# Opening of a fused recurrence and two MLPs: the triangular inverses dealt out anew over two engines, and the attention stages in another order

**Profile.** How to read it: one execution, slowest core, us unless ns; L and a number is a source line. 1 busy time by engine, 2 the same in 40 slices (tenths; PEclk the granted TensorE clock), 3 DMA queues, 4 the chain that set the end, 5 groups by cost and what they waited for, 6 DMA issues and landing times.

```text
span 1531.1 us, 37390 instructions
## 1 busy us (share of the span) xinstructions
PE 1388.8 (91%) x16320; PEld 1195.3 (78%) x16320; DVE 782.5 (51%) x1137; ACT 486.1 (32%) x861; POOL 397.7 (26%) x731
## 2 busy tenths in 40 slices
PE   3187879899898989999979999999999999999999
PEld 2176757777777877778767899899899998899898
DVE  7836637767767677554565543333333333333333
ACT  1032334444544544455554312121121212121111
POOL 0525447548448356440010101010010101010000
PEclk9996689999999989999999999999999999999999
DMA  5545554764754846542533301001010101000011
GB/s 145 120 107 123 140 135 103 177 159 113 194 139 119 198 115 149 140 123 68 159 116 120 126 6 38 1 1 38 1 39 0 39 1 38 1 1 1 1 48 56
DMA packets 143718, 130.06 MB, mean 85 GB/s; under 512 B 98628, under 2 KB 113988, under 8 KB 142532
## 3 DMA queue, kind: packets, MB, share of 16 engines
q1 hardware_dynamic: 111364, 92.93, 23.2%
q10 hardware_dynamic: 32192, 34.74, 8.6%
HBM read 107.19 MB, written 20.45 MB: 83 GB/s over the span
## 4 chain that ended last, share of the span: by engine, by line
PE 72%; DVE 11%; issue 5%; DMA 4%; POOL 4%; ACT 3%; SPq 2%; ACTq 0%; DVEq 0%; POOLq 0%
PE bank L739 31%; PE bank L747 21%; PE bank L779 6%; DVE CI L845 2%; POOL LU L1287 2%; PE bank L783 2%; POOL PROD L1285 2%; PE bank L573 1%; PE bank L711 1%; PE bank L560 1%; DMA LN<-blocks_scratch 1%; PE bank L716 1%; DVE KBT L856 1%; PE bank L676 1%; ACT GH L1182 1%
## 5 line engine op out<-in xcount | busy, mean ns | idle before, releaser
L747 PE MATMUL bank<-UC,HH 128*128 128x320 f32 x1536 | 345.6, 309 | 1.4 <-DVE X L1029 1.4
L1241 ACT ACTIVATE HH<-bank 128x512 fp32r<-128x512 f32 x192 | 114.1, 598 | 523.6 <-PE bank L739 523.6
L739 PE MATMUL bank<-XC_hi,UC 128*128 128x512 f32 x768 | 270.4, 392 | 1.2 <-DVE HL L1054 1.2
L1054 DVE SCALAR_TENSOR_TENSOR HL<-bank,HH 128x512 fp32r<-128x512 f32 x192 | 132.0, 691 | 254.6 <-ACT HH L1241 254.4
L747 PEld LDWEIGHTS bank<-UC,HH 128*128 128x128 f32 x1536 | 258.6, 188 | 3.8 <-DVE X L1029 1.8
L747 PE MATMUL bank<-UC,HL 128*128 128x320 f32 x768 | 237.0, 309 | 0.0
L1303 POOL TENSOR_TENSOR UC<-RAWC,UC 128x2816 fp32r<-128x2816 f32 x8 | 50.1, 6258 | 657.8 <-ACT UC L1209 657.8
L1033 DVE SCALAR_TENSOR_TENSOR X<-bank,P,X 128x320 f32<-128x320 f32 x168 | 92.5, 551 | 171.5 <-PE bank L747 171.5
L739 PEld LDWEIGHTS bank<-XC_hi,UC 128*128 128x128 f32 x768 | 144.1, 188 | 32.5 <-DVE HL L1054 1.5
L739 PE MATMUL bank<-XB_hi,U1B 128*128 128x512 f32 x384 | 148.8, 428 | 22.7 <-DVE XB_lo L937 15.3
L1287 POOL TENSOR_TENSOR LU<-LU,PROD 128x30 f32<-128x30 f32 (+4 forms) x330 | 161.1, 488 | 25.8
(11 more groups left out here) (112 smaller groups left out, 2571.4 us busy)
## 6 DMA issues: line engine op xcount, KB each, us to landing
U1R<-in_wb ACTq DMA_DIRECT2D x46, 384.0 KB, 3.3
U2R<-in_wb ACTq DMA_DIRECT2D x46, 320.0 KB, 3.8
RAWC<-in_wc SPq DMA_DIRECT2D x8, 1408.0 KB, 6.2
KBT<-in_kb SPq DMA_DIRECT2D x24, 416.0 KB
RV<-in_rv SPq DMA_DIRECT2D x12, 832.0 KB
VU<-in_vn SPq DMA_DIRECT2D x12, 640.0 KB
LN<-blocks_scratch SPq DMA_DIRECT2D x24, 256.0 KB, 4.0
CT<-in_w SPq DMA_DIRECT2D x24, 211.2 KB
```

What stands on the lines that cost most here:

```text
L739: t = pe.matmul(bank[i][:, :], lhs, rhs, start=n == 0, stop=n == len(pairs) - 1)
L747: t = pe.matmul(bank[i][:, 0:DM], g[:, f, cols], wt, start=f == 0 and n == 0, stop=f == n_f - 1 and n == 2)
L1054: dve.scalar_tensor_tensor(out=HL[step % 2][:, f, :], in0=bank[i][:, :], scalar=0.0, in1=HH[step % 2][:, f, :].bitcast(F32), op0=ALU.max, ...
L1241: act.activation(HH[step % 2][:, f, :], bank[i][:, :], ACT.Relu).then_inc(hh_c, 1)
```

**Starting point.**

| | before |
|---|---|
| time, median of 3 | 1529.98 us (1528.24 to 1530.09) |
| profiled execution, its own time | 1532.89 us |
| its span | 1531.1 us |
| PE busy | 1388.8 us, 91% |
| DVE busy | 782.5 us, 51% |
| ACT busy | 486.1 us, 32% |
| POOL busy | 397.7 us, 26% |
| mean granted TensorE clock | 0.967 |

**Task.**

```python
for t in range(S):
    y[:, :, t] = np.einsum('bhd,bhde->bhe', rt, state)
    Sa = np.einsum('bhde,bhe->bhd', state, at)
    state_decay = state * wt[:, :, None, :] - np.einsum('bhd,bhe->bhde', Sa, bt)
    state = state_decay + np.einsum('bhd,bhe->bhde', vt, kt)
...
r = np.maximum(x @ w_in, 0.0)
x = (r * r) @ w_out
...
for e in range(E):
    out += p[:, e:e + 1] * (np.maximum(x @ w1[e], 0.0) @ w2[e])
```

**Change tried.**

- Stage 0 is now inverted on GpSimd and stage 1 on VectorE (`LN1`, `LU1`, `LT1`); stage 2 is again GpSimd's, with lanes of its own (`LN2`). In VectorE's code `own` and `invert` are what they were, for j = 1 on the new tiles. Stage 2 is prepared before any corner.
- The attention parts of TensorE's banks grow from 4 to 7 until stage 2 begins (`narrow`), and a function `warm` issues small matmuls (26 in all) that nothing reads, after the first inverse is turned.
- Stage 2 is written out (`third_stage`), with 10 pieces; its inverse for stage 3 is started after `scores(3, 1)`, and stage 3's parts of the order are spread anew.
- In the stages from 3 on, the preparation of the second half x = 1 comes later: its `scan` stands behind `attend`, not behind `split_x`.
- The splits of x for the second MLP (`split_xs`, `first_unit`) stand elsewhere, and GpSimd's low part of a weight unit is written in 8 parts.

```diff
--- before.py
+++ after.py
...
+    def narrow(self, count):
+        self.at = 0
+        self.count = count
...
-        first = ExitStack()
-        LN0 = sb(first, "LN0", [128, HALF, HALF])
-        LU0 = sb(first, "LU0", [128, HALF // 2, HALF])
-        LT0 = sb(first, "LT0", [128, HALF, HALF // 2])
-        PROD0 = sb(first, "PROD0", [128, 128])
-        first.close()
+        second = ExitStack()
+        LN1 = sb(second, "LN1", [128, HALF, HALF])
+        LU1 = sb(second, "LU1", [128, HALF // 2, HALF])
+        LT1 = sb(second, "LT1", [128, HALF, HALF // 2])
+        PROD1 = sb(second, "PROD1", [128, 128])
+        LN2 = sb(second, "LN2", [128, HALF, HALF])
+        second.close()
...
+        UNIT_PARTS = 8
...
             def begin():
                 for x in range(2):
                     load_decays(0, x)
                     load_keys(0, x)
-                for x in range(2):
-                    load_decays(1, x)
+                for j in range(1, 3):
+                    for x in range(2):
+                        load_decays(j, x)
                 scan(0, 0)
                 reciprocal(0, 0, 0)
                 reciprocal(0, 0, 1)
@@ -304,126 +314,179 @@
                 scan(1, 0)
                 reciprocal(1, 0, 0)
                 scores(0, 1)
+                load_keys(1, 1)
                 save_blocks(0)
                 lanes(0)
-                load_keys(1, 1)
                 load_last(0)
+                own(0)
+                all_parts(0)
                 reciprocal(1, 0, 1)
                 scale(1, 0)
                 turn_kb(1, 0)
                 scan(1, 1)
                 reciprocal(1, 1, 0)
                 scores(1, 0)
+                load_keys(2, 0)
                 reciprocal(1, 1, 1)
                 scale(1, 1)
                 turn_kb(1, 1)
+                scan(2, 0)
+                reciprocal(2, 0, 0)
                 scores(1, 1)
+                load_keys(2, 1)
                 save_blocks(1)
                 lanes(1)
-                for x in range(2):
-                    load_decays(2, x)
-                    load_keys(2, x)
-                own(0)
-                all_parts(0)
-                own(1)
-                all_parts(1)
-                save(0)
-                bring(0)
+                load_last(1)
                 for g in range(2):
                     load_raw(g)
-                scan(2, 0)
-                reciprocal(2, 0, 0)
                 reciprocal(2, 0, 1)
                 scale(2, 0)
-                corner_first(0)
                 turn_kb(2, 0)
-                corner_last(0)
                 scan(2, 1)
                 reciprocal(2, 1, 0)
                 scores(2, 0)
+                reciprocal(2, 1, 1)
+                scale(2, 1)
+                turn_kb(2, 1)
+                own(1)
+                invert(1, 0)
+                scores(2, 1)
+                save_blocks(2)
+                lanes(2)
+                for part in range(1, len(CHUNKS_INV)):
+                    invert(1, part)
+                for x in range(2):
+                    load_keys(3, x)
+                save(0)
+                bring(0)
+                own(2)
+                all_parts(2)
+                warm(14)
+                corner_first(0)
+                warm(4)
+                corner_last(0)
                 right_sides(0, 0)
-                reciprocal(2, 1, 1)
-                load_last(1)
+                warm(4)
                 solve(0, 0)
-                scale(2, 1)
+                warm(4)
                 update(0, 0)
-                turn_kb(2, 1)
                 attend(0, 0)
                 save(1)
-                scores(2, 1)
+                warm(4)
+                output(0, 0)
                 bring(1)
-                output(0, 0)
-                save_blocks(2)
                 store_y(0, 0)
+                save(2)
+                right_sides(0, 1)
                 split_up(0)
                 split_down(0)
-                right_sides(0, 1)
                 corner_first(1)
-                lanes(2)
                 solve(0, 1)
                 corner_last(1)
-                own(2)
-                all_parts(2)
                 update(0, 1)
                 right_sides(1, 0)
+                bring(2)
                 attend(0, 1)
                 solve(1, 0)
                 output(0, 1)
                 store_y(0, 1)
+                load_last(2)
                 for x in range(2):
                     load_decays(3, x)
-                    load_keys(3, x)
                 update(1, 0)
-                load_last(2)
                 attend(1, 0)
                 split_up(1)
                 split_down(1)
                 output(1, 0)
                 store_y(1, 0)
+                right_sides(1, 1)
+                corner_first(2)
+                solve(1, 1)
+                corner_last(2)
                 scan(3, 0)
                 reciprocal(3, 0, 0)
-                right_sides(1, 1)
+                update(1, 1)
                 reciprocal(3, 0, 1)
                 scale(3, 0)
-                solve(1, 1)
-                save(2)
+                attend(1, 1)
+                turn_kb(3, 0)
                 scan(3, 1)
-                update(1, 1)
-                turn_kb(3, 0)
                 reciprocal(3, 1, 0)
-                attend(1, 1)
-                bring(2)
+                output(1, 1)
+                store_y(1, 1)
+                load_x(0)
+                for x in range(2):
+                    load_decays(4, x)
                 scores(3, 0)
                 reciprocal(3, 1, 1)
-                output(1, 1)
-                store_y(1, 1)
+                narrow()
+            def third_stage():
+                right_sides(2, 0)
                 scale(3, 1)
-                corner_first(2)
+                solve(2, 0)
                 turn_kb(3, 1)
-                load_x(0)
-                corner_last(2)
+                update(2, 0)
                 scores(3, 1)
                 save_blocks(3)
                 for x in range(2):
-                    load_decays(4, x)
                     load_keys(4, x)
                 lanes(3)
                 own(3)
+                all_parts(3)
+                attend(2, 0)
+                load_last(3)
+                split_x(0)
+                output(2, 0)
+                store_y(2, 0)
+                scan(4, 0)
+                reciprocal(4, 0, 0)
+                fill()
+                right_sides(2, 1)
+                reciprocal(4, 0, 1)
+                scale(4, 0)
+                fill()
+                turn_kb(4, 0)
+                scan(4, 1)
+                fill()
+                solve(2, 1)
+                reciprocal(4, 1, 0)
+                fill()
+                update(2, 1)
+                reciprocal(4, 1, 1)
+                save(3)
+                fill()
+                scores(4, 0)
+                scale(4, 1)
+                bring(3)
+                fill()
+                attend(2, 1)
+                fill()
+                turn_kb(4, 1)
+                fill()
+                output(2, 1)
+                store_y(2, 1)
+                for x in range(2):
+                    load_decays(5, x)
+                scores(4, 1)
+                save_blocks(4)
+                for x in range(2):
+                    load_keys(5, x)
+                fill()
+                corner_first(3)
+                lanes(4)
+                fill()
+                corner_last(3)
+                own(4)
                 for part in range(2):
-                    invert(3, part)
+                    invert(4, part)
             def stage(j):
                 ahead = j + 2 < NJ
                 following = j + 1 < NJ
                 new_block = j % 2 == 0
-                step = 0
-                def between():
-                    nonlocal step
-                    if j > 2 or step >= LAG:
-                        fill()
-                    step += 1
                 if following:
                     load_last(j + 1)
                     for part in range(2, len(CHUNKS_INV)):
@@ -432,60 +495,60 @@
                 if ahead:
                     scan(j + 2, 0)
                     reciprocal(j + 2, 0, 0)
-                between()
+                fill()
                 solve(j, 0)
                 if ahead:
                     reciprocal(j + 2, 0, 1)
                     scale(j + 2, 0)
-                between()
+                fill()
                 update(j, 0)
                 if new_block:
                     split_x(j // 2 - 1)
+                fill()
+                if ahead:
+                    turn_kb(j + 2, 0)
+                fill()
+                attend(j, 0)
                 if ahead:
                     scan(j + 2, 1)
-                between()
-                if ahead:
-                    turn_kb(j + 2, 0)
-                    reciprocal(j + 2, 1, 0)
-                between()
-                attend(j, 0)
```

(168 more changed lines are left out.)

23 lines of the change are left out of this document (12 added, 11 removed).

**After the run.** Slower: a run takes 1.9% more time than it did.

The change made the kernel slower: 1558.48 us (median of 4 runs, 1557.9 to 1565.52) against 1530.03 us for the kernel before in the same session, a ratio of 1.0192 with an interval of 1.0159 to 1.0225. The profiled execution took 1565.52 us, its span 1563.7 us.

A forecast was written before the change was run, and what follows sets the result against it. Successive inverses on GpSimd were taken to set the opening, and TensorE, nearly always busy, the time from about 210 us. Gains of 24 + 11 + 2 = 37 us gave 1493 us, range 1472 to 1513 us.

The forecast's parts named there:

- 24 us in the opening: Opening: stage 3's inverse ends near 175 instead of 205.5 us, 30 us less, counted as 24 after losses.
- 11 us at the split of x: Later stages: moving the second preparation away saves 11 of TensorE's 15.3 us of waits for the split of x.
- 2 us at the end: End of the kernel: the moved splits and the low part written in eight parts give 2 us.
- The strongest way to the other side: Later preparation delays scores, lanes and inverse; TensorE waits 5 us in nine stages, opening wins 10: 1540 us; slower, 0.05.
- 33 us, the length in the opening: GpSimd's inverses: each takes about 33 us from its lanes' landing to the turned result.
- 101 forecast: Opening: stage 2's inverse starts on GpSimd near 68 us and ends near 101 us, not 142.
- stage 3's lanes would then land near 140 us: Opening: stage 3's lanes can land near 140 us instead of 173, its inverse ending near 175 us.
- the four chunks of 11 us: Opening: stages 0 and 1 run without a wait for stage 2's inverse, four chunks of about 11 us.
- The first corner: Opening: it starts when stage 0's inverse returns, which should stay within 3 us of 72 us despite the slower engine.
- The clock: From 120 to 160 us it stood at 0.62; denser matmuls holding it would only let TensorE keep up.

The follow-up runs named there:

- after: The kernel with the whole change, against the kernel before: 1558.48 us, ratio 1.0192.

**Why the prediction was wrong.**

The forecast was 1493 us, 37 us faster; the kernel took 1558.48 us, 28 us slower.

**The main cause** is a change of order that the forecast's sum (24 us in the opening, 11 us at the split of x, 2 us at the end) had no term for: the fetch of stage j+1's inverse (`bring`) moved ahead of stage j+2's second scores. ScalarE and SyncE play their orders strictly. ScalarE's wait for that inverse (62.9 us in eight stages, no such wait before) now holds back a weight split, with it VectorE, and with it the evacuation of the scores; SyncE's queue holds back the scores' blocks in the same way and, by its rows, would have let them go only 0.9 us sooner. Either way the next inverse starts later, and TensorE stands 32.7 us at `attend`. Some 23 us of way and 39 us of inversion make a loop of 62.0 us a stage, against 59.3 us before, when TensorE was the later one by about 2 us. With only this fetch put back in the regular stages the kernel took 1534.12 us (1.0026 of before, 1.0192 with it ahead); with only this fetch moved ahead in the kernel before it took 1557.04 us (1.0179). How much of the price is ScalarE's wait and how much SyncE's was not tried apart.

**The strongest way to the other side, as the forecast put it:** that the later preparation would delay the scores and inverses, with TensorE waiting some 5 us in each of nine stages, 1540 us in all. The place was right: GpSimd's inverse no longer fits into a stage, and TensorE waited 4.7 us in each of seven stages. The sum was not: nine times 5 us less 10 us is 35 us slower, 1565 us and not 1540. It was given a chance of 0.05 in all, and of two movers only the smaller was named. The later preparation alone, in the kernel before, took 1541.1 us (1.009), and that this lies at the 1540 is luck; the fetch ahead of the scores costs the larger part. **The step that failed** is that the reordered regular stages were taken to cost nothing; they cost 19 us from stage 4's to stage 11's inverse (434.0 against 414.9 us). The trace of the kernel before had an inverse of 38 to 39 us in most regular stages, in a stage of 59 us, about 21 us from its end to the next one's start, and SyncE stored each of them but the last within about a microsecond of its end. That leaves some 2 us of room, so every move of a producer back or of a consumer forward had to be counted on that loop. The forecast counted it with 33 us, the length in the opening.

**The opening, 24 us expected, brought nothing.** GpSimd had stage 2's inverse early, at 101.6 us, 101 forecast; that the number fits is partly luck, since it started at 72.7 and not at 68 us and took 28.9 and not 33 us. But it was wrong that stage 3's lanes would then land near 140 us. They landed at 176.9 us, 173.1 before. The step that failed was the four chunks of 11 us: the updates of the state came at 93.5, 110.2, 121.3, 142.1 and 160.7 us, 17 us each. In the kernel before the first four were 17, 10 and 15 us apart, so 11 us was near the quickest alone. Stage 3's scores stand in the order behind these chunks. Before, the first half of them was made ahead of the return of stage 2's inverse, for which TensorE waited only 4.8 us, and the second half right behind it, evacuated by 156.3 us; in after the second half stands behind one more update, and is evacuated at 163.2 us.

Of the 36.5 us of waits for returned inverses, 31.7 were the first corner's, whose inverse did not come back sooner than before. The state was 8 us ahead at its fifth update (160.7 against 168.6 us) and 3 us behind at its seventh (242.6 against 239.5 us), stage 3's inverse having come later.

Loading the decays of stage 3 ahead of 1.5 MB of other data made its scan 5 us earlier and its inverse no earlier (175.6 and 175.2 us). What sets the 17 us a chunk was not isolated. The clock alone does not: from the second to the third update it took 11 us in after, mostly at the lower level (0.62 recorded), and 10 us before, at the upper. The small parts' handing over between engines and the work that the order sets between them are left.

**The first corner** was forecast within 3 us of 72 us. It missed that by less than 2 us. GpSimd finished stage 0's inverse at 66.4 us, 33 us after its start, as the forecast took from the opening; the small store of the turned result took 5.4 us instead of 1.7 us, with DMA at 0.72 of its time busy, and the corner could start at 76.6 us.

**The split of x.** Of TensorE's 15.3 us of waits for it, 11 us were to be saved by the later preparation; that was a wrong reading of one wait. In the kernel before with the later preparation alone, those waits are 14.7 us. They disappear in after, and the piece that needs the split then stands one later in its stage, because stage 2 holds 10 pieces and not 11. That this shift removes them agrees with the traces and was not tried alone.

**The clock.** The forecast held that denser matmuls might keep it up. The 30 warming matmuls did: from 90 to 100 us the same small matmuls took 223 ns with them and 316 ns without, and from 120 to 160 us, the stretch that the forecast named, the record rose from 0.62 to 0.74. Yet leaving them out changed the time by less than the runs can tell (1.0185 against 1.0192), and the first update by 0.3 us, since 5 us of them stood in the chain. The recorded clock alone would have said the reverse.

**The account.** By ratios to before: the later preparation costs 0.9%, measured in the old opening; the fetch ahead of the scores adds 1.7% (1.0192 less 1.0026); what is left over, the opening, the piece fewer and the moved splits together, gives back 0.6% (1.0026 less 1.009), 10 us. That last number is a difference of runs with other surroundings, and its parts were not separated; the 15 us of waits for x that are gone are as large as it.

**What to carry to other kernels.**

When one fixed order is played by several in-order engines, look at each blocking wait and ask what stands behind it on the same engine: a consumer's fetch moved one place ahead of a producer's work can close a loop over the slowest helper engine, even one busy 27% of the whole time. Compare that loop's length (its work at the speed it has in this stage, plus the way out and back) with the stage's period before moving anything. And a wait in an opening is worth only what the chain behind it gains: here stage 2's inverse was ready 39 us earlier, and the updates of the state still set when stage 3's could start.

**What the runs showed of the hardware.**

- GpSimd's inversion of a stage, the same instructions, took 28.9 us (72.7 to 101.6) when VectorE was busy for 8.1 of them, 31 to 34 us in the opening otherwise, and 37 to 40 us in the stages 4 to 10, with VectorE busy for 33.9 of 40.3 us in one. The Trainium skill says in the GPSIMD Engine Reference, "1. Specifications", that GpSimd shares its SBUF interfaces with VectorE and contends with those of VectorE's instructions that have two SBUF inputs (or run in a 2-port mode). The trace agrees only in part: stage 0's inverse took 33.2 us although VectorE was busy for 31.7 of them, so its busy share alone does not set the length, and no run here takes VectorE's instructions away alone.
- In the kernel without `warm` the granted clock is recorded as 1.00 from 60 us to past 100 us, but the small matmuls between 80 and 90 us took 305 ns, as they did under a recorded 0.50, and 227 ns later under 1.00. In the kernel before the same ones took 302 ns from 70 to 92 us, and 227 ns between 100 and 126 us, with 1.00 recorded for both. Ahead of the first fall the record must be checked against the length of a known matmul. The Trainium skill says in TensorE: Matmul & The Clock Gate, "What's actually happening", that the throttled clock is the default and activity releases it. The lengths agree: TensorE's first small matmuls after its idle time took the longer time in all three kernels, and those behind them, the shorter.
